# Reordered transfers, splits and copies in the first block, at the change of layers and at the end of an attention and two-layer feed-forward kernel

### Which function is being tuned?

```python
batch, n_heads, seq, head_dim = (8, 8, 576, 64)        # q, k, v
n_tokens, d_model, d_ff = (4608, 512, 2048)            # both layers

def _attn_ref(q, k, v):
    k_p = k.reshape(B, H, Sp, 8, D).mean(axis=3)       # 72 pooled keys
    v_p = v.reshape(B, H, Sp, 8, D).mean(axis=3)
    scores = scale * np.matmul(q, k_p.transpose(0, 1, 3, 2))
    scores = scores - np.max(scores, axis=-1, keepdims=True)
    attn = np.exp(scores)
    attn = attn / (np.sum(attn, axis=-1, keepdims=True) + 1e-09)
    return np.matmul(attn, v_p)

def _moe_ref(x, w_in, w_out):
    h = x @ w_in
    g = np.where(h >= 1, h, np.where(h <= -1, 0.0, (h + 1) ** 2 / 4))
    return g @ w_out

def _moe2_ref(x, w_in, w_out):
    h = x @ w_in
    g = h * (1.0 / (1.0 + np.exp(-h)))
    return g @ w_out

x = attn_out.transpose(0, 2, 1, 3).reshape(B * S, H * D)
return _moe2_ref(_moe_ref(x, ...), ...)
```

### What does the change do?

In the first block, the step in which load 16 is split by VectorE goes from 5 to 6; ScalarE does the attention slot that stands before the gate ahead of `gate_begin`; on SyncE's queue the load of the next keys goes behind a store and the fetch of probabilities, and the load of values behind the four stores of y. At the change of layers the loads of x go ahead of six weight loads. In the last block the four quarters of y are copied to four places (x_raw, no longer read) in place of two.

```diff
@@ -64,7 +64,7 @@
               9: (23, 24), 10: (25, 26), 11: (27, 28), 12: (29, 30), 13: (31,)}
 FIRST_LOW_POOL = {2: (11,), 3: (12,), 4: (13,), 5: (15,), 6: (17, 18), 7: (20,), 8: (22,), 9: (24,),
                   10: (26,), 11: (28,), 12: (30,)}
-FIRST_LOW_DVE = {4: (10,), 5: (14, 16), 7: (19,), 8: (21,), 9: (23,), 10: (25,), 11: (27,), 12: (29,),
+FIRST_LOW_DVE = {4: (10,), 5: (14,), 6: (16,), 7: (19,), 8: (21,), 9: (23,), 10: (25,), 11: (27,), 12: (29,),
                  13: (31,)}
 FIRST_BEGINS = {6: (20, 21, 22, 23), 7: (24, 25, 26), 9: (27, 28), 11: (29, 30), 12: (31,)}
 FIRST_POOLING = {3: ((0, 0),), 4: ((0, 1),), 6: ((0, 2),), 8: ((1, 0),), 9: ((1, 1), (1, 2)),
@@ -495,10 +495,10 @@
                 sp.wait_ge(q_turned, 4)
                 load_q(2, 0)
                 put_probs(0, 3)
+                store_pair(0, 1, 1)
+                take_probs(0, 3)
                 sp.wait_ge(kv_added, 12)
                 load_kv(k, 2, 0)
-                store_pair(0, 1, 1)
-                take_probs(0, 3)
                 sp.wait_ge(q_turned, 5)
                 load_q(2, 1)
                 put_probs(0, 4)
@@ -510,8 +510,12 @@
                 load_kv(k, 2, 1)
                 store_pair(0, 1, 3)
                 load_x(1, x_dram, 1, 1, 80)
-                sp.wait_ge(kv_added, 18)
-                load_kv(v, 2, 0)
+
+            def store_last_y():
+                for d in range(4):
+                    sp.wait_ge((y_copied_act, y_copied_dve)[d % 2], 2 * (2 * blocks - 1) + d // 2 + 1)
+                    at = (blocks - 1) * BLOCK + d * P
+                    sp.dma_start(out[at:at + P, :], x_raw[:, d, :]).then_inc(y_stored[d % 2], 16)
 
             def store_y(B, b, layer):
                 for d in range(4):
@@ -560,6 +564,8 @@
 
             first_attention_dmas()
             store_y(0, 0, 0)
+            sp.wait_ge(kv_added, 18)
+            load_kv(v, 2, 0)
             with sp.Fori(1, batches - 1) as b:
                 attention_dmas(b, (b + 2) % batches)
                 store_y(b, b, 0)
@@ -570,10 +576,12 @@
             for half in range(2):
                 load_x(blocks - 1, x_dram, blocks - 1, half)
             store_y(blocks - 2, blocks - 2, 0)
-            for i in range(SWAP_TAIL):
+            for i in range(SWAP_TAIL - 6):
                 load_weight(sp, W_PIECES + i)
             for half in range(2):
                 load_x(blocks, y_dram, 0, half)
+            for i in range(SWAP_TAIL - 6, SWAP_TAIL):
+                load_weight(sp, W_PIECES + i)
             store_y(blocks - 1, blocks - 1, 0)
 
             def block_dmas(b):
@@ -588,7 +596,7 @@
             block_dmas(0)
             with sp.Fori(1, blocks - 1) as b:
                 block_dmas(b)
-            store_y(2 * blocks - 1, blocks - 1, 1)
+            store_last_y()
 
             sp.wait_ge(kv_landed, 16 * (4 * batches - 2))
             for parity in range(2):
@@ -914,15 +922,19 @@
                     act.wait_ge(l2_done, B * FC + (s - 2))
                 nc.scalar.activation(g_hi[:, s % G_BUFS, :], t, ACT.Copy).then_inc(g_hi_done, 1)
 
-            def copy_y(B):
+            def copy_y(B, more):
                 for i in range(2):
                     if i == 0:
                         act.wait_ge(y_done, B * 3 + 1)
                     else:
                         act.wait_ge(y_done, B * 3 + 3)
-                    act.wait_ge(y_stored[0], B * 32 + 16 * (i + 1))
-                    nc.scalar.activation(y_sb[:, 0, :], ps_y[:, 2 * i, :], ACT.Copy
-                                         ).then_inc(y_copied_act, 1)
+                    if more:
+                        act.wait_ge(y_stored[0], B * 32 + 16 * (i + 1))
+                    elif i == 0:
+                        act.wait_ge(x_lo_done, 2 * blocks * KC)
+
+                    dst = y_sb[:, 0, :] if more else x_raw[:, 2 * i, :]
+                    nc.scalar.activation(dst, ps_y[:, 2 * i, :], ACT.Copy).then_inc(y_copied_act, 1)
 
             def split_and_load(s):
                 for n in FIRST_HIGH.get(s, ()):
@@ -954,9 +966,14 @@
             def one_block(B, layer, units=0, loads=lambda s: (), more=True, start=0):
                 for s in range(start, FC):
                     before, behind = slots_of(B, s)
+
+                    if start:
+                        for slot in before:
+                            attention_slot(B, slot, units)
                     gate_begin(B, s, layer)
-                    for slot in before:
-                        attention_slot(B, slot, units)
+                    if not start:
+                        for slot in before:
+                            attention_slot(B, slot, units)
                     if s == FC - 1 and more:
                         split_input(B + 1, 0)
                     gate_high(B, s)
@@ -968,7 +985,7 @@
                         attention_slot(B, slot, units)
                     for n in loads(s):
                         split_high(n)
-                copy_y(B)
+                copy_y(B, more)
 
             def first_keys(c):
                 act.wait_ge(kT_made, c + 1)
@@ -1142,7 +1159,7 @@
                     dve.wait_ge(sigmoid_done, (B - blocks) * FC + (s + 1))
                     nc.vector.tensor_tensor(t, t, h, ALU.mult).then_inc(g_done, 1)
 
-            def copy_y(B, units):
+            def copy_y(B, units, more):
                 if units > 0:
                     dve.wait_ge(x_stored, 80 * B + 16 * units)
                 for i in range(2):
@@ -1150,9 +1167,10 @@
                         dve.wait_ge(y_done, B * 3 + 2)
                     else:
                         dve.wait_ge(l2_done, B * FC + FC)
-                    dve.wait_ge(y_stored[1], B * 32 + 16 * (i + 1))
-                    nc.vector.tensor_copy(y_sb[:, 1, :], ps_y[:, 2 * i + 1, :]
-                                          ).then_inc(y_copied_dve, 1)
+                    if more:
+                        dve.wait_ge(y_stored[1], B * 32 + 16 * (i + 1))
+                    dst = y_sb[:, 1, :] if more else x_raw[:, 2 * i + 1, :]
+                    nc.vector.tensor_copy(dst, ps_y[:, 2 * i + 1, :]).then_inc(y_copied_dve, 1)
 
             def first_gates():
                 for s in (0, 2):
@@ -1192,7 +1210,7 @@
                         split_low(n)
                 if more:
                     split_input(B + 1)
-                copy_y(B, units)
+                copy_y(B, units, more)
 
             nc.vector.memset(kT[:], 0.0).then_inc(kT_zero, 1)
             nc.vector.memset(prob[:, :, keys:PAD], 0.0).then_inc(pad_zero, 1)
```

### Where does the old version spend its time?

The page is one execution under the profiler, slowest core; times in us unless marked ns, Lnnn a source line. Parts: engine busy times, 40 slices in busy tenths (PEclk is TensorE's granted clock), DMA queues, the critical chain, the costliest instruction groups (busy, mean ns, idle before and its releaser), DMA issues.

```text
span 1693.0 us, 21063 instructions
## 1 busy us (share of the span) xinstructions
PE 1673.6 (99%) x7588; PEld 1355.9 (80%) x7588; DVE 685.2 (40%) x900; ACT 507.5 (30%) x856; POOL 545.3 (32%) x418
## 2 busy tenths in 40 slices
PE   8999999999999999999999999999999999999998
PEld 6777777787877778788887888888888888888887
DVE  7866656475765647442464221212121212121211
ACT  5442232332323233232344222322232223222222
POOL 6653524244352434322222222222222222222221
PEclk9999999999999999999999999999999999999999
DMA  8654525344352534420123110101010101010000
GB/s 217 165 152 97 127 69 121 95 100 110 82 129 65 121 96 100 110 62 1 59 97 112 32 50 1 50 0 50 0 50 0 50 0 50 0 50 0 25 0 25
DMA packets 139799, 114.99 MB, mean 68 GB/s; under 512 B 86676, under 2 KB 95892, under 8 KB 139764
## 3 DMA queue, kind: packets, MB, share of 16 engines
q1 hardware_dynamic: 138036, 111.38, 24.6%
q10 hardware_dynamic: 1728, 3.15, 0.6%
HBM read 74.65 MB, written 39.85 MB: 68 GB/s over the span
## 4 chain that ended last, share of the span: by engine, by line
PE 93%; DVE 2%; DMA 2%; SPq 1%; issue 0%; ACT 0%; POOL 0%; DVEq 0%; ACTq 0%
PE ps_h L676 15%; PE ps_y L676 15%; PE ps_h L677 15%; PE ps_h L678 15%; PE ps_y L678 15%; PE ps_y L677 15%; PE ps_a L646 2%; PE ps_a L617 2%; DMA second_k<-in_k_dram 1%; PE ps_a L633 0%; DMA pT<-p_dram 0%; DVE win_lo L1047 0%; SPq L397 0%; SPq L378 0%; DMA x_raw<-y_dram 0%
## 5 line engine op out<-in xcount | busy, mean ns | idle before, releaser
L1269 POOL TENSOR_TENSOR g_lo<-g_tmp,g_hi 128x512 fp32r<-128x512 f32 x286 | 369.9, 1293 | 1100.2 <-ACT g_hi L915 1100.2
L676 PE MATMUL ps_h<-x_hi,win_hi 128*128 128x512 f32 x1144 | 451.5, 395 | 0.5 <-DVE g_tmp L1139 0.3
L677 PE MATMUL ps_h<-x_lo,win_hi 128*128 128x512 f32 x1144 | 446.2, 390 | 0.0
L678 PE MATMUL ps_h<-x_hi,win_lo 128*128 128x512 f32 x1144 | 445.9, 390 | 0.0
L1143 DVE TENSOR_TENSOR g_tmp<-g_tmp,ps_h 128x512 f32<-128x512 f32 x144 | 99.0, 688 | 577.4 <-ACT g_tmp L905 577.4
L676 PEld LDWEIGHTS ps_h<-x_hi,win_hi 128*128 128x128 f32 x1144 | 215.2, 188 | 58.1 <-issue 12.2
L678 PEld LDWEIGHTS ps_h<-x_hi,win_lo 128*128 128x128 f32 x1144 | 215.2, 188 | 45.4
L677 PEld LDWEIGHTS ps_h<-x_lo,win_hi 128*128 128x128 f32 x1144 | 215.1, 188 | 43.0
L915 ACT ACTIVATE g_hi<-g_tmp 128x512 fp32r<-128x512 f32 x286 | 180.5, 631 | 225.7 <-DVE g_tmp L1139 121.4
L676 PE MATMUL ps_y<-g_hi,wout_hi 128*128 128x512 f32 x576 | 227.8, 395 | 1.0 <-POOL g_lo L1269 1.0
L678 PE MATMUL ps_y<-g_hi,wout_lo 128*128 128x512 f32 x576 | 224.3, 389 | 0.0
(11 more groups left out here) (121 smaller groups left out, 1246.1 us busy)
## 6 DMA issues: line engine op xcount, KB each, us to landing
p_dram<-x_raw SPq DMA_DIRECT2D x28, 384.0 KB, 2.3
y_dram<-y_sb SPq DMA_DIRECT2D x36, 256.0 KB, 2.1
x_raw<-y_dram SPq DMA_DIRECT2D x18, 512.0 KB, 4.2
out_dram<-y_sb SPq DMA_DIRECT2D x36, 256.0 KB, 2.1
kv_raw<-in_k_dram SPq DMA_DIRECT2D x15, 576.0 KB
kv_raw<-in_v_dram SPq DMA_DIRECT2D x15, 576.0 KB
x_raw<-x_dram SPq DMA_DIRECT2D x16, 512.0 KB, 4.1
q_pair<-in_q_dram SPq DMA_DIRECT2D x120, 64.0 KB, 4.8
```

Of the source, the lines that this page charges most:

```text
L676: mm(dst, w_h, a_h, start=first, stop=False)
L677: mm(dst, w_h, a_l, start=False, stop=False)
L678: return mm(dst, w_l, a_h, start=False, stop=last)
L1269: nc.gpsimd.tensor_tensor(g_lo[:, s % G_BUFS, :], gate_place(B, s), g_hi[:, s % G_BUFS, :].bitcast(F32), ALU.subtract).then_inc(g_lo_done, 1)
```

### How fast was the old version?

| | before |
|---|---|
| time, median of 3 runs | 1694.46 us |
| profiled execution: time / span | 1694.82 us / 1693.0 us |
| TensorE busy | 1673.6 us (99%), 7588 matmuls |
| VectorE / ScalarE / GpSimd busy | 685.2 (40%) / 507.5 (30%) / 545.3 us (32%) |
| TensorE busy in 0 to 90 us of the span | 79.84 us |
| TensorE busy in 90 to 180 us | 86.62 us, granted clock 0.98 |
| TensorE busy in 885 to 925 us (change of layers) | 38.92 us |
| TensorE busy in 1600 us to the end | 88.18 of 93.00 us |

### What was expected?

TensorE, busy 99% of the span, sets the time, so only its standstills can be given back: 2.0, 1.1, 3.9, 1.0 and 1.5 make minus 9.5 us, less 0.5 for new waits, giving 1685.5 us, within 1683.3 and 1689.5.

### Did it help?

The edit saved 0.62% of the run time.

The changed kernel took 1685.7 us (median of four runs, 1684.54 to 1686.3) against 1695.55 us (four runs, 1694.07 to 1699.36) before: 0.9938 times the time before, with a 95% interval of 0.9919 to 0.9956. That is 9.85 us less. The size of the gain is known to a microsecond or two only: 14 more executions of the kernel before, made beside the first experiments, have a median of 1694.07 us (1691.93 to 1699.38), from which the changed kernel is 8.4 us away.

The account below looks back on a forecast made before the run.

Parts of the forecast that it names:

- five places: First block's start (2.0 and 1.1 us), its end (3.9), change of layers (1.0), last copy (1.5): minus 9.5 us.
- the forecast had 3.9: First block's end: with y's stores first, TensorE's 2.2 us wait and 1.7 us of clock loss both go.
- 1.7 us for the lower clock: Behind the wait at the first block's end: granted clock 0.83 over ten microseconds, 1.7 us of lost work, expected gone.
- The wait for the attention tail's copy, 2.0 us: First block's start: split a step later and copy out of ps_a ahead of the gate, both in time: minus 2.0 us.
- The wait for probabilities, 1.1 us: Later in the first block: probabilities fetched ahead of the load of keys land in time: minus 1.1 us.
- The change of layers, 1.0 us: Low part TensorE wanted came 1.0 us late; x loaded ahead of six weights is there long before: minus 1.0 us.
- the end, 1.5 us: Last copy waited for a store out of its half of y_sb; with four places it begins at once: minus 1.5 us.
- The allowance of 0.5 us for new waits: 0.5 us taken off the gain for small new waits, mostly the moved split coming just ahead of the step needing it.

Follow-up runs that it names:

- the run with three parts put back: Changed kernel with the keys' load ahead of the probabilities' fetch, x behind all weight loads, and the last y in two places again: 1691.42 us, one run.

### Why was the prediction right?

The prediction was 1685.5 us and the time 1685.7 us. It summed five places, four at which TensorE stood still and the last copy behind its last matmul, and held that each would close. All five did, with 9.9 us in the traces against the forecast 9.5, from which 0.5 had been taken off for new waits. The places and their sizes were foreseen; that the total came within 0.2 us is in part luck. In the profiled pair a later start, where nothing was changed, cancelled 1.3 us of the gain, and the start alone scatters by 3 us between the profiled executions (one piece of work that should be the same in all began at 31.45 to 34.63 us). The time before moved too: the forecast counted from 1694.46 us, the comparison with the result from 1695.55, and 14 later executions have a median of 1694.07.

**The main cause of the measured gain is the order of two transfers at the end of the first block.** The stores of y had stood behind a load of 576 KB of values in the one queue. The first store was seen so late that ScalarE and VectorE made their second copies 7.5 us after their first (4.7 in the changed kernel), VectorE took the next block's scores late, and TensorE stood 2.2 us, and then ran at 1.2 GHz for some 3 us. With only this order put back the kernel took 1691.0 us (0.9974 times the 1694.07 us measured beside it; the changed kernel is at 0.9938 of its 1695.55 us), and the stretch of TensorE's work across this place came back to 31.60 us against 27.62 (31.62 before). That is 4.0 us, of which 3.85 are left further on, of the 9.9; the forecast had 3.9. The time itself rose by 5.3 us, 1.6 of them a later start in the profiled pair.

**Which half of that order mattered.** The prediction held that the stores waited for the load, which itself waited for GpSimd, and that they shared the queue with it. With the wait for GpSimd alone put ahead of the stores nothing was lost (the stretch took 27.34 us, the kernel 1685.4 us in one execution), so the load ahead of the stores is the cause. Of the 3.1 us by which the second copy came later with the load ahead, only 0.35 us were a later issue of the stores; the other 2.8 us lie between their issue and the release of the copy.

**The clock.** The prediction booked 1.7 us for the lower clock behind the wait, read from 0.83 over ten microseconds. With the load ahead and TensorE given useless products during the wait, the granted clock stayed at 1.00 and the stretch took 1.09 us less, or 1.45 without a new wait of 0.36 us that the earlier arrival brought (the kernel took 1688.4 us). So it was right to book the clock as a consequence of the standstill, at nearly the right size. The Trainium skill, in "TensorE: Matmul & The Clock Gate", section "What's actually happening", says that the gate passes half or all of the pulses according to how busy the engine has been; this trace agrees, with 0.50 between 141 and 144 us before the change and 1.00 in the run with TensorE kept busy.

**The wait for the attention tail's copy, 2.0 us.** Forecast 2.0, measured 2.17. The prediction said that ScalarE's copy stood behind a gate which stood behind VectorE's long split, and moved both the split and the copy. It did not name the queries that VectorE turns behind the same split, for which TensorE waits as well: with the split alone put back the copy was early and 1.59 us were lost all the same. With ScalarE's order alone put back 1.26 us were lost, in a run in which VectorE was late for another reason. So both edits were needed, and no fixed share belongs to either.

**The wait for probabilities, 1.1 us.** Forecast 1.1, measured 1.27. The mechanism was right: the fetch stood behind the load of keys, which waited for GpSimd; put back in the changed kernel, this order sent the fetch out at 93.98 us in place of 90.79. There the wait was 1.8 us and the clock fell behind it, 3.5 us in all in one execution, against the 1.27 us that the place had cost before. So the price of a place does not stay the same when others are closed. The greater part of the difference, 1.6 us, is the clock, and why the fetch took 0.7 us longer to land is open.

**The change of layers, 1.0 us, and the end, 1.5 us.** Measured 1.10 and 1.52; with both put back 0.95 and 1.52 us were lost.

**The allowance of 0.5 us for new waits was not borne out in its reason.** The moved split, 1.38 us long, held nobody up. The only new wait was about 0.4 us just behind the change of layers, where TensorE waited for the gate's product; it is already in the 1.10 us above. It is not there each time: in the five other runs with this order of transfers TensorE waited 0, 0, 0, 0.19 and 0.62 us at that point.

### What carries over to other kernels?

Where an engine is busy 99% of the span, list its few waits, and for each ask what the late thing stood behind; in one queue in program order, a large load that nobody needs soon costs what it delays (here 4 us of TensorE's time), while a wait of 0.6 us ahead of the same stores cost nothing. A standstill of about two microseconds can bring the lower clock with it, here 1.5 to 1.7 us behind a wait of 2.2; look for it in the profile's stretches before pricing a wait. When two engines' work stands behind the same long instruction, moving one of them out gives little: list all that TensorE needs at the place. And price a place again after closing its neighbours, since its cost can change.

### What did the runs show of the hardware that was not expected?

**The clock at the start scatters between executions of the same code.** Up to 30 us all these kernels run the same instructions by their edits. TensorE's values of the first batch's fourth pair (the last of the early ones) began at 31.45 us before the change, at 33.02 us in the changed kernel's profile, at 34.63, 32.88, 32.85, 33.42, 31.59 and 32.78 us in the six experiments. It goes with the granted clock between 12 and 22 us: 1.00 where it began at 31.45 and 31.59 us, 0.83 at 32.78 to 32.88 us, 0.66 to 0.68 at 33.02 to 34.63 us. Between 12 and 22 us the changed kernel had (busy time by stretch; the clock is the third number from the end):

```profile
12.00:22.00 10.00, 7.83 (x38) 5.78 (x38) 7.42 (x14) 4.06 (x8) 7.79 (x11) 0.66 1.00 245
```

and the kernel before

```profile
12.00:22.00 10.00, 6.29 (x43) 4.05 (x42) 8.96 (x17) 5.59 (x12) 7.83 (x11) 1.00 0.98 253
```

Two other runs of the changed kernel had a mean clock of 1.000 and spans of 1682.7 and 1683.4 us, 1.0 to 1.7 us below the profiled one. Why the clock falls there in some executions and not in others these runs do not tell; nor is the clock the only scatter: two executions of the kernel before, both with a mean clock of 1.000, had spans of 1690.1 and 1693.8 us. So a difference of 1 to 2 us between two single runs of this kernel can come from the start alone, and the distances between pieces of work are the safer reading.

**Not each standstill of 2 us lowers the clock.** Before the change TensorE stood 2.01 us at 65 us, and the clock stayed at 1.00 between 60 and 70 us; nor did it fall behind 1.81 us at 41 us in the run with ScalarE's order put back. It stood 2.17 us at 138 us, and 1.80 us at 102 us in the run with three parts put back, and the clock fell to 0.50. And the fall at 141 us need not come in each execution: it alone takes the mean clock to about 0.999 (an estimate: 1.7 of 1693 us), yet two of 14 executions of the kernel before, and one of nine with the load put back ahead of the stores, had a mean of 1.000.

**A tiny VectorE instruction can take as long as GpSimd's work beside it.** The 128x8 tensor_scalar took 0.49 us in the changed kernel and 2.98 us with ScalarE's order put back, with two GpSimd instructions of 1.29 us beside it, and ended when they did. The Trainium skill, in "SBUF — State Buffer", section "Who interferes with whom", says that VectorE in its two-port modes and GpSimd lock each other out for a whole instruction; the times here agree with that, though no run shows whether this instruction ran in such a mode, and the hold lasted for two of GpSimd's instructions. The split of load 16, another kind of instruction, took 4.27 us before the change, 4.26 us with it put back and 1.38 us a step later; each time it ended 0.55 us after the end of one of GpSimd's instructions beside it (61.59, 63.23 and 69.75 us). That it was held by them is likely from this but not tested.
